# Padding rows of a dispatch buffer written by region during the steps, instead of behind each count at the end

### Which function is being tuned?

```
x = attention(r, k, v, w, u)      # 4 batches, 8 heads, 768 steps, D = 48: 3072 tokens x 384
x = solu_mlp(x, w_in, w_out, g)   # 384 -> 1024 -> 384, SoLU with layer norm
# top-1 mixture of experts, E = 8, F = 1024:
idx = argmax(x @ w_gate);  gate = softmax(x @ w_gate)[idx]
for e in range(E):
    mask = idx == e
    if not mask.any(): continue
    out[mask] = gate[mask] * (relu(x[mask] @ w1[e]) @ w2[e])
```

### Which lines change?

Padding rows no longer go behind the counts. One padding tile is written to the end of `xs` early, from a tile of `XO[1]`. From there, in every step, SyncE issues two DMAs inside DRAM, each of which writes one block of 128 padding rows in the region of all eight experts (1,024 rows of 1,544 bytes); the last step has three, 25 in all. A scatter waits until the blocks that its rows can fall in have landed. The eight DMAs behind the counts and the waits on them are gone. The number of tiles of an expert counts `count > -1` in place of `count > 0`, so that it is at least one.

```diff
-        PADROW = A[0][:, :, :].rearrange("p x t -> p (x t)")[:, 0:XW]
+        PADROW = XO[1][:, 0, 0:XW]
...
-        def pad_rows(eng, experts):
-            eng.wait_ge(s["padpos_ready"], 1)
-            for e in experts:
-                row = eng.value_load(PADPOS[0:1, e:e + 1], min_val=0, max_val=E * CAP - P)
-                eng.dma_start(xs[bass.ds(row, P), :], PADROW).then_inc(s["pads_out"], 16)
...
+            def set_rows(c):
+                if c == 0:
+                    sp.wait_ge(s["padrow_ready"], 1)
+                    sp.dma_start(xs[E * CAP:ROWS, :], PADROW).then_inc(s["pad_tile_out"], 16)
+                    sp.wait_ge(s["pad_tile_out"], 16)
+                else:
+                    sp.wait_ge(s["rows_set"], 32 * c)
+                for b in range(2 * c, 2 * c + 2 if c < NG - 1 else CAP // P):
+                    region = xs[0:E * CAP, :].rearrange("(e r) x -> r e x", e=E)[b * P:(b + 1) * P, :, :]
+                    sp.dma_start(region, xs[E * CAP:ROWS, :].unsqueeze(1).to_broadcast([P, E, XW])).then_inc(s["rows_set"], 16)
...
             load_rows(2)
+            set_rows(0)
             for g in range(1, NG + 1):
...
                     load_rows(g + 2)
+                if g < NG:
+                    set_rows(g)
...
-            sp.wait_ge(s["padrow_ready"], 1)
-            sp.dma_start(xs[E * CAP:ROWS, :], PADROW).then_inc(s["pad_tile_out"], 16)
...
-            pad_rows(sp, range(E // 2))
             sp.wait_ge(s["xst_done"], 1)
...
                     pool.wait_ge(s["gate_ready"], c + 1)
+                    pool.wait_ge(s["rows_set"], 32 * (c + 1) if c < NG - 1 else 16 * (CAP // P))
                     pool.wait_ge(s["pos_ready"], c + 1)
...
-            for ap, pat, base in ((K128[:, :], [[P, NT]], 0), ...
+            nc.gpsimd.memset(K128[:, 0:1], -1.0)
+            for ap, pat, base in ((K128[:, 1:NT], [[P, NT - 1]], P), ...
...
-                if g == NG:
-                    pool.wait_ge(s["y_done"], NG - 1)
+                if g == 1:
                     nc.gpsimd.memset(PADROW, 0.0).then_inc(s["consts"], 1)
...
             first_rows = [row_of(j) for j in range(4)]
-            pool.wait_ge(s["pad_tile_out"], 16)
-            pool.wait_ge(s["pads_out"], 16 * E)
...
-            nc.vector.tensor_tensor(PADPOS[:, :], PM[0][:, 0:E], ECAP[:, :], ALU.add).then_inc(s["padpos_ready"], 1)
...
+                elif m == 2:
+                    act.wait_ge(s["pad_tile_out"], 16)
                 nc.scalar.activation(XO[c % 2][:, m % 2, :], X2, ACT.Copy, scale=SC[m % 2][:, :]).then_inc(s["x2_copied"], 1)
...
-            pad_rows(act, range(E // 2, E))
```

More of the change, by code:

```diff
@@ L106, in build @@
         IDQ = [sb(f"IDQ{q}", [P, 1], i32) for q in range(4)]
-        PADPOS = sb("PADPOS", [P, E], i32)
         K128 = sb("K128", [P, NT])
@@ L140, in build @@
                  "rank_done", "rank_copied", "counted", "pj_ready", "pair_counted", "pos_summed", "pos_ready", "id_ready",
-                 "cnt_done", "padrow_ready", "pad_tile_out", "padpos_ready", "pads_out", "tab_step", "table_ready",
+                 "cnt_done", "padrow_ready", "pad_tile_out", "rows_set", "tab_step", "table_ready",
                  "raw_in", "first_low", "w_part_done", "w1_split", "w2_split",
@@ L378, in _ @@
             pool.wait_ge(s["consts"], 4)
-            for ap, pat, base in ((K128[:, :], [[P, NT]], 0), (JIO[:, :], [[1, JX]], 0), (J128[:, :], [[P, JX]], 0),
+            nc.gpsimd.memset(K128[:, 0:1], -1.0)
+            for ap, pat, base in ((K128[:, 1:NT], [[P, NT - 1]], P), (JIO[:, :], [[1, JX]], 0), (J128[:, :], [[P, JX]], 0),
                                   (ECAP[:, :], [[CAP, E]], 0), (REV[:, :], [[-1, E]], E)):
```

### What did one profiled run look like?

The page is one execution under the profiler, slowest core; times in us unless marked ns, Lnnn a source line. Parts: engine busy times, 40 slices in busy tenths (PEclk is TensorE's granted clock), DMA queues, the critical chain, the costliest instruction groups (busy, mean ns, idle before and its releaser), DMA issues.

```text
span 787.2 us, 25257 instructions
## 1 busy us (share of the span) xinstructions
PE 729.9 (93%) x10137; PEld 633.0 (80%) x10138; DVE 474.4 (60%) x842; ACT 300.4 (38%) x575; POOL 350.2 (44%) x393
## 2 busy tenths in 40 slices
PE   6898999999999999999999859999999999999993
PEld 3687788888878888887888727999999999999993
DVE  6997988887888878788885670374345255400000
ACT  4243332332333243343435303444444444444441
POOL 6621332415243262714314222566565666655552
PEclk9899999999999999999999989999999999999998
DMA  8440413214061331423001445334345333111100
GB/s 329 157 151 2 143 35 130 104 62 163 15 230 39 126 119 48 160 94 114 24 2 51 163 140 163 119 119 142 97 150 160 116 120 117 37 40 41 44 20 10
DMA packets 30904, 80.63 MB, mean 102 GB/s; under 512 B 3738, under 2 KB 14277, under 8 KB 29280
## 3 DMA queue, kind: packets, MB, share of 16 engines
q1 hardware_dynamic: 24608, 62.55, 23.4%
q0 software_dynamic: 5632, 15.99, 6.2%
q10 hardware_dynamic: 576, 0.79, 0.3%
HBM read 68.08 MB, written 12.62 MB: 103 GB/s over the span
## 4 chain that ended last, share of the span: by engine, by line
PE 35%; issue 23%; POOL 19%; DVE 12%; ACT 2%; POOLq 2%; DMA 1%; SPq 0%; DVEq 0%; ACTq 0%
PE PH L1125 10%; POOL LNT L438 8%; PE PM L1158 7%; PE PL L1037 5%; POOL out_rows L423 3%; PE PL L1069 2%; DVE HE L591 2%; POOL RKW L415 2%; DVE NMAX L580 2%; DVE T L531 2%; DVE RKW L524 2%; PE PH L1312 2%; PE PL L1334 2%; POOL XT L430 1%; PE PL L1145 1%
## 5 line engine op out<-in xcount | busy, mean ns | idle before, releaser
L1334 PE MATMUL PL<-WB,LNT 128*128 x744 | 137.2, 340 | 2.4 <-POOL LNT L438 2.4
L1312 PE MATMUL PH<-WB,XT 128*128 x558 | 138.1, 400 | 0.9 <-POOL XT L430 0.9
L1125 PE MATMUL PH<-WB,XT 128*128 128x512 f32 x432 | 114.6, 410 | 17.8 <-DVE XT L573 14.8
L1334 PEld LDWEIGHTS PL<-WB,LNT 128*128 128x128 f32 x744 | 128.1, 188 | 2.6 <-issue 2.6
L1312 PEld LDWEIGHTS PH<-WB,XT 128*128 128x128 f32 x558 | 102.5, 188 | 24.0 <-issue 1.2
L654 DVE CAST WB<-RAW 128x512 fp32r<-128x512 f32 x84 | 45.6, 557 | 123.5 <-PE PH L1312 76.6
L438 POOL TENSOR_TENSOR LNT<-HE,LNT 128x512 fp32r<-128x512 f32 x62 | 83.7, 1368 | 69.8 <-ACT HE L994 69.7
L1158 PE MATMUL PM<-WB,LNT 128*128 128x394 f32 x576 | 112.2, 347 | 1.1 <-DVE LNT L603 1.1
L1125 PEld LDWEIGHTS PH<-WB,XT 128*128 128x128 f32 x432 | 78.8, 191 | 38.9 <-DVE XT L573 20.3
L1158 PEld LDWEIGHTS PM<-WB,LNT 128*128 128x128 f32 x576 | 102.8, 188 | 3.1 <-issue 1.3
L524 DVE TENSOR_TENSOR RKW<-RKW,T 112x1024 f32<-112x1024 f32 x60 | 89.1, 1485 | 23.1 <-PE PL L1037 23.1
(11 more groups left out here) (160 smaller groups left out, 1048.5 us busy)
## 6 DMA issues: line engine op xcount, KB each, us to landing
RAW<-in_w SPq DMA_DIRECT2D x32, 768.0 KB, 4.5
RKW<-in_rkw SPq DMA_DIRECT2D x12, 1024.0 KB, 5.3
RAW<-in_rk_rows SPq DMA_DIRECT2D x12, 768.0 KB, 4.4
RKW<-xs POOLq DMA_DIRECT2D x33, 193.0 KB, 2.7
RKW<-in_rkw SPq DMA_DIRECT2D x12, 512.0 KB, 6.2
V<-in_v SPq DMA_DIRECT2D x12, 384.0 KB, 6.6
RKW<-in_w_in SPq DMA_DIRECT2D x1, 1536.0 KB, 9.8
RAW<-in_w_out SPq DMA_DIRECT2D x1, 1536.0 KB, 15.6
```

The source lines that it names most:

```text
L1125: last = nc.tensor.matmul(PH[:, 512 * half:512 * half + 512], XT[m % 2][x][:, k * P:(k + 1) * P], WIN[w][:, k, 512 * half:512 * half + 512 ...
L1312: last = nc.tensor.matmul(PH[:, 512 * half:512 * half + 512], XST[x][:, k * P:(k + 1) * P], WB[:, bass.ds(off + (w * WSZ + k * F + 512 * h ...
L1334: last = nc.tensor.matmul(PL[:, F + 512 * par:F + 512 * par + DM], HRT[x][:, k * P:(k + 1) * P], WB[:, bass.ds(off + ((2 + w) * WSZ + k * ...
```

### How fast was the old version?

| what | value |
|---|---|
| profiled execution, its own time | 788.79 us |
| its span | 787.2 us |
| mean granted clock of TensorE | 0.985 |
| TensorE busy | 729.9 us, 93% |
| VectorE busy | 474.4 us, 60% |
| ScalarE busy | 300.4 us, 38% |
| GpSimd busy | 350.2 us, 44% |
| DMA moved | 80.63 MB, mean 102 GB/s |
| TensorE busy in 84 to 254 us | 162.08 of 170 us |
| TensorE busy in 456 to 472 us | 10.56 of 16 us, granted clock 0.85 |
| TensorE busy in 472 to 787 us | 300.75 of 315 us, granted clock 0.99 |
| DMA engines busy in 84 to 254 / 254 to 430 us | 0.29 / 0.23 |

### What was expected?

TensorE was taken to bound the steps and expert tiles, idle at the hand-over; 4.5 us gained there, with at most 1 us lost to contention, gave 784.5 us as likeliest, range 780 to 793.

### What happened to the run time?

New time over old: 1.023, so slower.

The changed kernel takes 810.55 us (median; 804.76 to 813.72) against 790.91 us (787.35 to 796.19) for the kernel before in the same series: 1.023 times as long, 95% interval 1.014 to 1.033. The profiled execution took 804.76 us, its span is 803.2 us; it is the shortest of the four, so its profile shows 16.0 us of the loss of 19.6 us between the medians.

The account below looks back on a forecast made before the run.

Parts of the forecast that it names:

- What bounds the kernel: Whole kernel: TensorE bounds the steps and the expert tiles and is idle where one hands over to the other.
- The hand-over: Between steps and expert stage: without the padding DMAs the first load goes out at 463.6, not 468.08, 4.5 us gained.
- the last scatter: In the hand-over: issued by GpSimd until 460.07, landing at 462.8, with the next issue 0.8 us later.
- The price of the blocks: In each step: 0.12 us a packet, so two blocks of 2,048 packets on 16 engines take about 15 us.
- The way to the other side that was named: Steps: 0.3 us packets, 38 us of blocks a step, chunk loads 12 us late, 930 us; slower by over 1%: 0.18.
- they fit where the queue is free, the loads stand ahead of them: In each step: about 15 us of blocks go behind the last load, in 28 us before the next load.
- at most 1 us of contention: Whole kernel: the added 25 DMAs, 39.5 MB beside 80.6, lose at most 1 us to contention in all.
- the 28 us: In a step: the stretch from its last load at 331.5 to the next load at 359.5, taken as free.
- nothing else would move on TensorE: TensorE: ScalarE's extra wait and GpSimd's earlier memset cost nothing; the 31 tiles stay as they are.

### Why was the prediction wrong?

The main cause of the result, 810.55 us in place of 784.5 us, is this: in three of the twelve steps the padding rows, 25 blocks of 1,024 packets in all, or the weights that wait behind them are still moving over the 16 DMA engines when TensorE comes to the small matmuls at the turn of the step. Its next instructions, which come as packets of 16 KB over the same engines, then arrive late. TensorE stands still for 1 to 5 us at a time, and its clock falls to 1.2 GHz at the longer gaps. In the profiled execution this made the steps 18.45 us longer (455.75 to 474.20 us), with pauses in which TensorE waited for nothing that the profile shows ("issue") of 15.4 us against 5.7 us.

What shows it:

- The place of the pauses. In all eight profiled executions every issue pause of the steps of over 0.4 us stands a multiple of 256 instructions from the others, many of them inside a run of 64 matmuls without any wait. The kernel before has such pauses too, of 0.2 to 0.7 us.
- The packets. TensorE resumes 1.2 to 1.8 us behind the end of a packet of the queue "instruction" in 99 of 100 of these pauses. What is late is the start of the packet, not its move (1.0 to 1.4 us at the longest gaps). At the turns of the kernel before, with the engines otherwise idle, it starts 0.7 to 1.8 us after TensorE has begun on the 256 instructions ahead; at the fifteen gaps of over 2.8 us of the changed kernel and of two kernels with the blocks moved towards the turn it starts 3.2 to 6.1 us after, with the hardware queue at 0.96 to 1.09 of the 16 engines.
- The times. With all but five blocks cut to 8 bytes a packet, and every DMA, packet and wait kept, the kernel took 789.27 us against 791.43 us before (ratio 0.997); with one whole block in a step from the fourth pair of blocks on, 794.02 us against 793.16 us before (0.999); with the same bytes moved to the turn of every step, 868.03 us (1.093).

Point by point:

- What bounds the kernel, TensorE in both stages with a hand-over between them, was right.
- The hand-over was to become 4.5 us shorter, since the eight DMAs behind the counts and their 8.01 us wait go. It became 4.0 us shorter (15.09 to 11.09 us). But it is no longer the last scatter that ends it: the first load goes out at 482.32 us, 3.4 us behind the end of the table at 478.96 us, and in between GpSimd reads four row numbers from the table, which before lay hidden behind the padding DMAs. The two ways happened to cost nearly the same, so that the gain came out near the forecast is luck in part.
- The price of the blocks was right: 0.12 us a packet and 15 us a step were forecast, 0.11 us and 14 us measured. The way to the other side that was named, packets of 0.3 us with SyncE behind and chunk loads late, did not come about: no wait of TensorE in the steps was ended by a chunk load.
- The step that failed is "they fit where the queue is free, the loads stand ahead of them", from which at most 1 us of contention was taken; the steps lost 18.45 us. It holds for two blocks in an ordinary step: there they end at about 318 us, and the turn begins at 321.7 us. It was carried over to steps with more in the queue: four blocks fall into the second step, in the seventh two loads of the first expert's weights stand behind the blocks, and five blocks follow each other in the eleventh. Even the step from which the 28 us were read isn't free; the kernel before issues two loads of weights in it, behind the last chunk load:

```profile
331.55 6.60 SPq L218 DMA_DIRECT2D RAW<-in_w  x2
```

  And it looked only at transfers that the program issues. The packets of 16 KB that feed the instructions, 71 of them in either kernel, run over the same 16 engines, and they are needed fastest at the turn (351 to 359.4 us in that step), the last third of the stretch.
- That nothing else would move on TensorE was wrong in a second way: the gaps lower the clock. Behind the gap of 4.9 us, 15 us ran at 0.51 of the full clock, worth about 7 us.

The Trainium skill, "Runtime: NRT & Kernel Launch", section "Instruction fetch mechanics", says that an engine's sequencer drives a DMA queue of its own and refills its instructions in blocks of 16 KB, 256 instructions, and that the cost of this is mostly hidden. The trace agrees with both figures: 1.16 MB in 71 packets, and pauses that stand multiples of 256 instructions apart. It also shows where the cost isn't hidden. At the turns of the kernel before TensorE works through 256 instructions in 2.2 to 3.9 us. The next 256 take about as long to come, even with idle engines: 0.7 to 1.8 us until their packet starts, about 1.1 us for the packet, and at least 1.2 us more until TensorE runs on. With full engines the three together were 6 to 9 us.

What stays open: the profile has no record of how full TensorE's instruction supply is, nor of when a fetch is asked for; so it isn't shown whether the request or its turn on a full engine is the slow part ahead of a packet. Nor was the clock held up to tell its share from that of the gaps, and two spells at the lower clock in the second step have no pause ahead of them. In the expert stage, where the last instruction packet had moved 21 us earlier, three blocks made a tile's rows 3.6 us late instead; that was seen in one execution.

### What carries over to other kernels?

Before a transfer is put where the DMA queues look idle, ask what TensorE does there: a stretch of small matmuls uses up instructions fastest, and instructions come over the same DMA engines. Look at the fullest step and not at an ordinary one, and at all that is queued in it. A bulk transfer has to end before such a stretch, not only before the next load, and writing less (here no expert reaches row 513, and 20 of 25 blocks are never read) is worth more than spreading it. A gap of 3 us on TensorE cost about twice its length here, as the clock is halved behind it: with the second block of a step moved later, a gap of 3.0 us was followed by 6.8 us at half the clock.

### What did the runs show that was not expected?

- The same 39.5 MB cost 20 us or 75 us depending on when in a step they move (810.55 and 868.03 us, against 790.91 and 793.16 us before).
- Issue waits of TensorE, which the profile ties to nothing, can be read against the queue "instruction" in short windows, and by counting instructions: a packet of about 1.1 us, matmuls again 1.2 to 1.8 us behind its end, and 256 instructions or a multiple from one such place to another.
- A packet that reads and writes DRAM, 1,544 bytes, took 0.11 us in the mean; the hardware queue's packets in the kernel before, of 2.5 KB in the mean, took 0.12 us.
- The four register loads and the issue behind a table made on VectorE took 3.4 us on GpSimd before its first DMA went out.
